# Block-causal attention by pairs of heads: scores in two row groups of TensorE, one joint tile for the two half tiles, and a new order of every engine

### Which function is being tuned?

```python
def _attn_ref(q, k, v) -> np.ndarray:
    B, H, S, D = q.shape
    block = 64
    scale = 1.0 / np.sqrt(D)
    scores = scale * np.matmul(q, k.transpose(0, 1, 3, 2))
...
    mask = block_i >= block_j
    scores = np.where(mask, scores, -1000000000.0)
    scores = scores - np.max(scores, axis=-1, keepdims=True)
    attn = np.exp(scores)
    attn = attn / (np.sum(attn, axis=-1, keepdims=True) + 1e-09)
    return np.matmul(attn, v).astype(np.float32)
...
    gate = 1.0 / (1.0 + np.exp(-(x @ w_gate)))
    val = x @ w_val
    return (gate * val @ w_out).astype(np.float32)
...
    for e in range(E):
        h = np.maximum(x @ w1[e], 0.0)
        out += p[:, e:e + 1] * (h @ w2[e])
```

### What does the change do?

The steps of single heads become 16 bodies of a pair each (and two more to drain), each engine's order in a body written out by hand.

- Scores of tiles 0 to 3: no stacking, so the twelve transfers a pair are gone. Each head's q and k stay in 64 rows, head 0 in rows 0 to 63 and head 1 in rows 64 to 127. Three matmuls a head (low x high, high x low, high x high) over 64 rows each, the two heads alternating, each into a bank of its own. A tile is now 128 (j + 1) keys wide, and the mask closes the last 64 for the first 64 queries.
- The half tiles of the two heads are one joint tile of 128 rows: q holds head 0's 64 queries and head 1's with zeros in the other rows, so a matmul over 128 rows makes both. It has no mask.
- Row maxima of both heads are one instruction, there are nine `exp` for ten, eight copies and eight subtractions of transposed probabilities for twelve each, 25 transposes for 30, and 28 matmuls with v for 32.
- A tile's scores lie in a slot of two banks, and two slots alternate; the next tile in a slot waits for both `exp` of the tile two before. `prep` of the next pair goes to `ov`, not to `st`.
- The output of a head is copied whole by ACT, 128 rows (`halves`), and written to `x1d` with both halves kept apart, twice the bytes. VectorE's addition goes. Instead the later load of `xb` reads the high halves, and a second transfer issued by GpSimd adds the low halves as it writes.
- GpSimd splits v in two pieces a pair in one place, and all extra work given to it falls in one place of the body, between the scaling of tile 1 and that of tile 2.
- The loading of q takes four transfers a pair for three.

The diff, cut to its core:

```diff
...
-STEPS = 5 * HEADS
-TAIL = 17
-X1_RING = 2
+PAIRS = HEADS // 2
+TILES, EXPS, TURNS, BEATS = 5, 9, 8, 10
...
-        qhl = [sb(f"qhl{u}", [P, 2, FRAME], F32R) for u in range(2)]
-        qlh = [sb(f"qlh{u}", [P, 2, FRAME], F32R) for u in range(2)]
-        khl = [sb(f"khl{u}", [P, 2, S], F32R) for u in range(2)]
...
+    UNIT = [(0, BOTH, 0, 1), (1, BOTH, 0, 2), (2, 0, 0, 3), (2, 1, 0, 3), (3, 0, 0, 4), (3, 1, 0, 4),
+            (J, BOTH, 0, 3), (J, BOTH, 3, 5)]
...
+            for n in range(PAIRS + 2):
+                head_out(n - 2, 0)
+                next_v(n - 1)
+                head_out(n - 2, 1)
+                next_q(n + 1)
+                next_k(n + 1)
                 with_sp(sp, n)
...
+            for n in range(PAIRS + 2):
+                beat = BEATS * n
+                inverted(n - 1, 2)
+                normalize(n - 1, 3, 0)
+                split_v(n - 1, 0)
+                split_v(n - 1, 1)
+                normalize(n - 1, 3, 1)
+                inverted(n - 1, 3)
+                normalize(n - 1, J, 0)
+                inverted(n, 0)
+                normalize(n, 0, 0)
+                normalize(n, 0, 1)
+                normalize(n, 1, 0)
+                normalize(n, 1, 1)
+                for i in range(0, 10):
+                    with_pool(pool, beat + i)
+                inverted(n, 1)
+                normalize(n, 2, 0)
+                normalize(n, 2, 1)
...
+            def output(n, h):
+                if exists(n):
+                    act.wait_ge(o_ps, 2 * n + h + 1)
+                    after(act, x1_out[h], 16 * n)
+                    nc.scalar.activation(halves[:, h, :], ov[:, 256:832], ACT.Copy).then_inc(o_ok, 1)
...
+                    nc.vector.tensor_reduce(nmax[:, n % 2, 2 * j:2 * j + 2],
+                                            st[:, slot(n, j):slot(n, j) + 2, 0:P * (j + 1)], AX.X, ALU.max,
+                                            negate=True).then_inc(nmax_ok, 1)
...
-            def output(g):
-                dve.wait_ge(o_hi, g + 1)
-                nc.vector.tensor_tensor(x1_head(g), ov[64:128, 192:768], x1_head(g), ALU.add).then_inc(o_ok, 1)
...
+                for x, (left, right) in enumerate(((qtl, kth), (qth, ktl), (qth, kth))):
+                    for h in range(2):
+                        rows = slice(64 * h, 64 * h + 64)
+                        nc.tensor.matmul(scores_of(n, j, h), left[u][rows, P * j:P * j + P],
+                                         right[u][rows, 0:P * (j + 1)], start=(x == 0), stop=False)
+                for h in range(2):
+                    rows = slice(64 * h, 64 * h + 64)
+                    mm = nc.tensor.matmul(scores_of(n, j, h)[:, P * j + 64:P * j + P], maskrow[rows, :],
+                                          ones[rows, :], start=False, stop=True)
+                mm.then_inc(qk_ps, 1)
...
+                for i in range(2):
+                    for x, (left, right) in enumerate(((qtl, kth), (qth, ktl), (qth, kth))):
+                        mm = nc.tensor.matmul(joint_scores(n)[:, i, :], left[u][:, TAIL_AT:TAIL_AT + P],
+                                              right[u][:, HALF * i:HALF * i + HALF], start=(x == 0), stop=(x == 2))
+                mm.then_inc(qk_ps, 1)
...
+                for c in range(CHUNKS):
+
+                    z = (0, 0, 0, P, 2 * P)[c]
+                    for x, (pa, pz) in enumerate(((pah, pzh), (pal, pzl))):
+                        left = vs[u][:, c, h, :, :].rearrange("p a d -> p (a d)")
+                        if c < 2:
+                            nc.tensor.matmul(ov[:, 256 + P * c:512], left, pa[u][:, h, 2 * P * c:(2 * P, 3 * P)[c]],
+                                             start=(c == 0 and x == 0), stop=(c == 1 and x == 1),
+                                             skip_group_check=True)
+                        mm = nc.tensor.matmul(ov[:, 512 + z:512 + ZW], left, pz[:, h, c, z:ZW],
+                                              start=(c == 0 and x == 0), stop=(c == CHUNKS - 1 and x == 1),
+                                              skip_group_check=True)
+                mm.then_inc(o_ps, 1)
...
+            for n in range(PAIRS + 2):
+                beat = BEATS * n
+                scores(n, 0)
+                scores(n, 1)
+                with_pe(pe, beat, exp_ok, pt_lo)
+                transposes(n - 1, T2A)
+                output(n - 2, 1)
...
+                scores(n, 2)
+                transposes(n - 1, T2B)
+                transposes(n - 1, T3A)
...
+                prep(2 * n + 2)
...
+                transposes(n - 1, T3B)
+                scores(n, 3)
...
+                transposes(n - 1, TJA)
+                prep(2 * n + 3)
+                transposes(n - 1, TJB)
...
+                scores_joint(n)
...
+                transposes(n, T0)
+                transposes(n, T1)
+                output(n - 1, 0)
...
+        def add_first_xb(pool, c):
+            pool.wait_ge(xb0_high[c], 32)
+            for h in range(2):
+                pool.dma_start(xb[64 * h:64 * h + 64, c, :], x1d[h, 1, :, c, 0:SUPER], accum_op=ALU.add)                    .then_inc(xb0_in[c], 16)
...
+                if j == 2 * GUNITS + 7 and s + 1 < SUPERS:
+                    add_xb(pool, s + 1)
```

More of the change, by code:

```diff
@@ L197, in _ @@
-            for n in range(2, PAIRS):
-                pair(n, last=(n == PAIRS - 1))
+            for n in range(PAIRS + 2):
[4 more added lines that the diff above has]
+                next_k(n + 1)
                 with_sp(sp, n)
-            for n in range(PAIRS - 3, PAIRS):
-                pair_out(n)
         @block.gpsimd
@@ new lines, in transposes @@
+            def transposes(n, i):
+                if not exists(n):
+                    return
+                j, h, c0, c1 = UNIT[i]
+                pe.wait_ge(norm_ok, EXPS * n + (2, 4, 5, 6, 7, 8, 9, 9)[i])
+                after(pe, pt_lo, TURNS * n + i - 1)
+                at = 0
+                for head in (0, 1) if h is BOTH and j != J else (h,):
+                    for c in range(c0, c1):
+                        tile = joint if j == J else probs[head][j]
+                        mm = nc.tensor.transpose(pt[:, (TURNS * n + i) % 2, at:at + P], tile[:, P * c:P * c + P],
+                                                 ident[:, :])
+                        at += P
+                mm.then_inc(pt_ps, 1)
@@ L435, in prep @@
+            def prep(p):
+                if p >= 2 * PAIRS:
+                    return
+                src, got, loads = ((qn, q_in, 64), (kn, k_in, 48))[p % 2]
+                pe.wait_ge(got, loads * (p // 2) + loads)
+                if p > 1:
+                    pe.wait_ge(prep_lo, p)
+                    if p % 2 == 0:
+                        after(pe, o_ok, p - 4)
                 for t in range(CHUNKS):
```

621 lines of the change are left out of this document (311 added, 310 removed).

### Where does the old version spend its time?

How to read it: one execution, slowest core, us unless ns; L and a number is a source line. 1 busy time by engine, 2 the same in 40 slices (tenths; PEclk the granted TensorE clock), 3 DMA queues, 4 the chain that set the end, 5 groups by cost and what they waited for, 6 DMA issues and landing times.

```text
span 1454.2 us, 22282 instructions
## 1 busy us (share of the span) xinstructions
PE 1408.1 (97%) x7816; PEld 1284.5 (88%) x7816; DVE 906.8 (62%) x1569; ACT 728.8 (50%) x1472; POOL 426.2 (29%) x675
## 2 busy tenths in 40 slices
PE   4998998999999999999999999999999999999999
PEld 3877777899998989899999989899899999899897
DVE  4888889778545536376884636364768647364453
ACT  4777878666444324264663525253546436243341
POOL 3555657544201212021541112021224312022100
PEclk9999999999999999999999999999999999999999
DMA  7787887123214122132232132131232312131302
GB/s 168 188 203 185 213 210 186 50 68 86 87 30 145 58 73 73 44 101 74 73 92 83 54 106 73 44 102 44 73 96 66 100 58 73 44 102 44 103 8 80
DMA packets 201198, 136.76 MB, mean 94 GB/s; under 512 B 66144, under 2 KB 170624, under 8 KB 201088
## 3 DMA queue, kind: packets, MB, share of 16 engines
q1 hardware_dynamic: 199504, 134.42, 33.3%
q10 hardware_dynamic: 1520, 0.89, 0.3%
q0 software_dynamic: 64, 0.04, 0.1%
HBM read 97.55 MB, written 9.44 MB: 74 GB/s over the span
## 4 chain that ended last, share of the span: by engine, by line
PE 86%; DVE 7%; SPq 2%; DMA 1%; issue 1%; ACT 1%; POOL 0%; DVEq 0%; ACTq 0%; POOLq 0%
PE pb L940 27%; PE pb L941 26%; PE pb L942 26%; DVE ptl L335 2%; PE pt L400 2%; DVE nmax L313 2%; SPq L146 1%; PE ov L425 1%; PE st L388 1%; PE st L436 1%; DVE x1p L348 1%; PE st L389 1%; DVE qtl L341 1%; DMA qn<-in_q_dram 1%; SPq L138 1%
## 5 line engine op out<-in xcount | busy, mean ns | idle before, releaser
L940 PE MATMUL pb<-xch,ul 128*128 128x384 f32 x1176 | 397.5, 338 | 1.4 <-ACT u2b L773 1.0
L942 PE MATMUL pb<-xch,uh 128*128 128x384 f32 x1176 | 393.5, 335 | 0.0
L941 PE MATMUL pb<-xcl,uh 128*128 128x384 f32 x1176 | 393.3, 334 | 0.0
L720 POOL TENSOR_TENSOR us<-ura 128x256 f32<-128x256 f32 x84 | 62.3, 741 | 851.5 <-DVE ul L664 833.3
L940 PEld LDWEIGHTS pb<-xch,ul 128*128 128x128 f32 x1176 | 220.7, 188 | 15.1 <-issue 8.2
L942 PE MATMUL pb<-ch,rh 128*128 128x512 f32 x576 | 224.6, 390 | 0.0
L941 PE MATMUL pb<-cl,rh 128*128 128x512 f32 x576 | 224.5, 390 | 0.0
L940 PE MATMUL pb<-ch,rl 128*128 128x512 f32 x576 | 224.0, 389 | 0.0
L941 PEld LDWEIGHTS pb<-xcl,uh 128*128 128x128 f32 x1176 | 220.8, 188 | 0.4
L942 PEld LDWEIGHTS pb<-xch,uh 128*128 128x128 f32 x1176 | 220.7, 188 | 0.0
L832 DVE TENSOR_TENSOR cl<-craw,ch 128x512 fp32r<-128x512 f32 x132 | 92.4, 714 | 111.4 <-ACT ch L767 111.0
(11 more groups left out here) (104 smaller groups left out, 2552.6 us busy)
## 6 DMA issues: line engine op xcount, KB each, us to landing
ura<-in_moe_w_dram SPq DMA_DIRECT2D x96, 256.0 KB, 3.1
craw<-in_moe_w_dram SPq DMA_DIRECT2D x96, 256.0 KB, 2.7
ura<-in_moe_w_gate_dram SPq DMA_DIRECT2D x36, 256.0 KB, 3.2
ura<-in_moe_w_val_dram SPq DMA_DIRECT2D x36, 256.0 KB, 3.2
craw<-in_moe_w_out_dram SPq DMA_DIRECT2D x36, 256.0 KB, 2.9
qhl<-qth SPq DMA_DIRECT2D x32, 144.0 KB, 2.9
qhl<-qtl SPq DMA_DIRECT2D x32, 144.0 KB, 2.9
qlh<-qtl SPq DMA_DIRECT2D x32, 144.0 KB, 3.1
```

The costliest lines, as they stand in the source:

```text
L720: nc.gpsimd.tensor_tensor(us[:, 0, :], a21, a22, ALU.add).then_inc(us_ok, 1)
L940: nc.tensor.matmul(acc, lhs[1], rhs[0], start=start, stop=False, skip_group_check=True)
L941: nc.tensor.matmul(acc, lhs[0], rhs[1], start=False, stop=False, skip_group_check=True)
L942: return nc.tensor.matmul(acc, lhs[0], rhs[0], start=False, stop=stop, skip_group_check=True)
```

### What were the times without the change?

| what | value |
|---|---|
| median of 3 runs | 1454.06 us |
| the profiled execution, its own time | 1456.03 us |
| its span, first to last instruction | 1454.2 us |
| PE, DVE, ACT, POOL busy, share of the span | 97%, 62%, 50%, 29% |
| mean granted TensorE clock | 0.996 |
| chain that ended last: PE, DVE | 86%, 7% |
| transfers, packets | 136.76 MB, 201198 |

### What was expected?

PE bounds the kernel, DVE close behind in attention. A pair takes 11.6 work + 1.6 waits + 0.7 extra = 13.9 us; 50.1 won before the dense stages, 46.6 net, takes 1456.03 to 1409.4, median 1408 us; range 1388 to 1432.

### What happened to the run time?

Change in run time: -3.7%.

The changed kernel takes 1400.81 us, the median of four runs (1398.37 to 1401.9), against 1453.99 for the kernel before in the same comparison: a ratio of 0.9628 with a 95% interval of 0.9605 to 0.9651, 53 us faster. The forecast was 1408 in a range of 1388 to 1432.

The account below looks back on a forecast made before the run.

Parts of the forecast that it names:

- First scores: Opening of the attention stage: first scores start at 10.0 us, 5 us earlier than before.
- PE's work of a body: Attention pair: PE takes 11.6 us for 13.2, with scores 4.3, transposes 2.5, product with v 3.8, prep 1.0.
- the lower bound of 2.0: Score tiles 0 to 3: 2.0 us a pair if the two heads overlap in full; 2.8 was taken.
- Waits: PE's waits in an attention pair: 1.6 us for 2.1, bounds 0.6 and 3.6.
- Extra work: Work for the dense stages strewn into attention pairs: costs 0.7 us a pair for 1.1.
- ACT and DVE: Attention pair: ACT falls from 11.8 to 10.8 us, DVE from 12.6 to about 9.1.
- The sum: Whole kernel: 50.1 us won before the first dense product, less 2.0, 1.0 and 0.5, leaves 46.6.
- row groups give nothing: Rival, score tiles: scores take 3.9 us for 2.8, 15 us more in all, 1423; chance 0.08.
- A drain at each change: Rival, PE's six full/half-height changes a body: 0.17 us each, 1.0 a pair, 14 more, 1422; chance 0.12.
- Same waits: Rival, attention pairs: the period stays at the clean 15.3 us, 20 us more, 1428; chance 0.16.
- All better: Rival, attention pairs: weights load side by side, waits fall to 0.9, 12.4 us a pair, 1387; chance 0.09.
- The clock: Rival, attention stage: TensorE's clock at 1.2 GHz for half the stage, 81 us more, 1489; chance 0.07.

Follow-up runs that it names:

- the heads apart: Changed kernel with full-height transposes put between head 0's and head 1's matmuls in score tiles 2 and 3: 1420.11 us, single run.
- The run with the bytes back: Changed kernel plus three unawaited 576 KB transfers a body within SBUF, restoring the stacking's 1.7 MB a pair: 1407.66 us, single run.

### Why was the prediction right, and where a size was off?

The direction, the place and the range were right. But the forecast of a body came near because two errors of 0.8 us cancelled: PE's scores were put 0.8 too long, and the changes between full and half height, which cost 0.8, were put at nothing. By its own steps:

- **First scores.** Forecast 10.0, measured 9.58. Bodies 0 and 1: forecast 10 and 12, measured 10.8 and 11.8, and that at a clock of 1.00 where the forecast had reckoned with 0.88.
- **PE's work of a body.** The product with v was put at 1.83 a head plus a start; measured 1.89 (70.85 to 72.74 in the trace after). The least step of 0.115 for a matmul was carried over to half-height ones, and with it 2.8 us for the tiles 0 to 3. **This is the term that was mis-sized.** From the first matmul to the mask the four tiles take 0.39, 0.44, 0.63 and 0.81, together 2.27, and without their four starts of 0.08 that is 1.95: the lower bound of 2.0, in which weights load side by side as well. The step of 0.115 holds for each row group, not for the engine.
- **Changes of height.** The sum has no term for them, and the rival that had one was given 0.12. **This is the term that was left out.** Six changes were priced there at 0.17 each, 1.0 a body; by the steps read above it is 0.17 three times and 0.09 three times, 0.8 a body, 11 us over fourteen bodies.
- **Waits.** Forecast 1.6, measured 1.1: 0.45 at T3B and 0.28 at the start of the product with v, the two places named (about 0.3 each), and 0.37 at the transposes T0 and T1 (the gap between 78.63 and 79.05, and a smaller one behind it), which were not named. Of the clean 12.38 us that leaves 10.5 for PE's own work, for the 11.6 forecast.
- **Extra work.** Forecast 0.7 a body, measured 13.35 - 12.38 = 1.0 (13.35 is 219.14 less 32.17, the start of body 2, over 14). The step that GpSimd's extra work costs nothing was wrong: it stood in one place behind two issues that take 1.6 us together, ACT waited for it, and with the fall of the clock that was 3.6 us in bodies 8 and 9. I had named the transposes that wait for the scaling as what hangs on GpSimd, and not ACT's copy of the sums.
- **ACT and DVE.** ACT was forecast at 10.8 us a body and has 10.9. DVE was forecast at 9.1 and has 11.1 (busy from 69.54 to 81.92). The base of 12.6 was too low: the 80 us of the row hold 5.0 pairs, not 5.2, and a clean pair before (47.83 to 63.04) has 13.0. Counted that way overlapping instructions count once, while the savings were taken from whole durations. As such they were right (3.6 for 3.5), but they came out of a sum of 15.0, and half a microsecond came back in the additions ahead of the inverse (0.64 before, 1.16 now, four each). It changed nothing in clean bodies, but it hid how little room DVE had for extra work: bodies 8, 12 and 14 are long where DVE has 12.6 to 14.7 us to do.
- **The sum.** 14 x 0.55 less for the bodies gives 7.6, the opening is 0.2 longer, and behind the first dense product 1.9 were lost where 3.5 were forecast: 55.7 of span for 46.6.

The rivals: *row groups give nothing* fell with the heads apart. *A drain at each change* did not fall: its cost is there, 0.8 of the 1.0 that it asked, and its 1422 is off mainly because the scores were cheaper and the waits shorter. *Same waits* fell with the clean body; its 20 us also set the clean 15.3 beside a 13.9 that has the extra work in it. *All better* had loading side by side and the shorter waits right, and a clean body of 11.7; the 0.7 up to 12.38 is what it lacked, the changes of height, and then the long bodies. It gave 1387. *The clock* was wrong for the stage, but right as a danger: in the changed kernel it fell once, for some 7 us after a wait of 1.9, and it fell in most of the experiments, and in the kernel before (a mean of 0.88 from 15 to 35 us), for 3 to 14 us at a time.

What the change was worth by part: clean bodies 2.9 us for each of 16 pairs, some 46 of the 57.6. Of these 2.9, by the prediction's steps for the kernel before and the measured ones now, PE's own work is 13.2 - 10.5 = 2.7, the changes of height take 0.8 back, and waits give 1.0; this split is an estimate. The opening is 5.4. What remains, some 6 us, lies in the first bodies and in the pairs with extra work. The run with the bytes back shows that the stacking's bytes cost time just where there are extra loads; how much each part has in the 6 us is not shown.

### What carries over to other kernels?

Count a queue that issues transfers as an engine: issues per period times 0.65 us, against the period, before the bytes are looked at. When work for a later stage is strewn into a full pipeline, check each piece for the engine that waits for it in order, and for what stands behind that wait; a piece that came 1.3 us late cost 3.6 us here, half of it after the wait was over. Where matmuls of half height save time, keep them together: each change between full and half height took 0.17 us on the way there and 0.09 on the way back. And in a ring of engines an order that removes the one visible wait should be tried, not trusted: it cost 5 to 7 us.

### What did the runs show that was not expected?

- Two matmuls over 64 rows each, in different halves, run fully side by side, weights and columns: 0.11 us for a pair of 128 columns, 0.17 for a pair of 384. The order does not have to alternate: three of one head followed by three of the other take the same 0.63 us. Full-height work in between stops it: 0.63 for each head.
- A change between full and half height costs PE time: 0.20 us from a last transpose to half-height scores for 0.03 to full-height ones, and 0.13 from a mask to the next transpose for 0.04. With six changes that is 0.8 of the 12.38 us of a body.
- An issue on SP's queue takes 0.64 to 0.69 us from one to the next: 0.64 for the 144 KB of a stacking transfer (69.75 to 70.39 in the kernel before), 0.69 for 8 KB (12 in 8.23 us). With 26 in a pair the period is 16.9.
- After PE had waited 1.9 us in a stretch in which it was busy 2.3 of 4 us, the granted clock fell to its lower level for some 7 us, and the next body took 2.1 us more than the same body in the run in which it did not fall. After a like stretch (2.28 of 4 us) it fell in one run and not in another.
